# Attention, routed experts and a gated network on one core: the gate table stored from its own layout and gathered among the experts, and a projection that runs three blocks behind

## The chip, the core and the metric

The kernel runs on one core of a Trainium2 chip. Five engines share the work: PE (TensorE, the matrix engine, which loads weights on a path of its own beside the matmuls), DVE (VectorE), ACT (ScalarE), POOL (GpSimd) and SP (SyncE, which here only issues DMAs). Each runs its own list of instructions in order, and they wait for each other by semaphores. The metric is the time of one execution on the device in microseconds, the median of several runs.

## What is computed

Three layers over 3072 tokens (4 batches of 768) of width 384. The first is a gated linear attention with 8 heads. The second picks one of 8 experts for each token and multiplies the result by the expert's probability, the gate. The third multiplies two projections with each other and projects the product back.

```python
# experts
logits = xn @ en.T / tau
expert_idx = np.argmax(logits, axis=1)
...
gate_w = probs[np.arange(N), expert_idx]
...
    h = np.maximum(x[mask] @ w1[e], 0.0)
    out[mask] = gate_w[mask, None] * (h @ w2[e])
# last layer
a = x @ w_a
b = x @ w_b
return (a * b @ w_out).astype(np.float32)
```

The gate is a factor of each token's row, and the last layer is quadratic in its input, so the kernel leaves the gate out of both and multiplies the final row by the gate's square.

## The kernel before

All matrices are float32 and are multiplied as a sum of three products of high and low parts (hi x hi, hi x lo, lo x hi). ACT makes the high part of each operand, DVE the low part.

**Stages.** The attention and the routing logits run to about 185 us. The routing follows: DVE and PE sort the tokens by expert. DVE writes `token` (which token stands at each place of the sorted order), `out_row` (the row of the output) and `gate` (the gate of each token, 128 partitions by 24 columns, in the tokens' own order). The experts run from 208 to 429 us, the last layer from 429 us to the end.

**The experts.** They work in groups of up to 432 sorted tokens (eight groups in this data). For each group PE computes `up` (72 matmuls, L858), then the first third of `down` (24, L869), then the transposes of the *next* group's tokens (12, L846), and then the other two thirds (48). POOL fetches the tokens of a group from `xd` in memory by four indirect DMAs (`gather_x`, L470) into `xin`; the DMAs of a group may start when the group before has been transposed out of `xin`. They need `source`, the index lists of groups 1 to 14, which SP loads by 14 small DMAs (L367). SP then loads the experts' weights group by group (L373, L353).

**The last layer.** It takes the sorted tokens in six units `u` of 512 tokens and for each runs over twelve blocks `f` of 128 of the 1536 hidden columns. `features(u, f)` (L917) is 18 matmuls of 512 columns into two of banks 0 to 3, one for each of a and b. ACT copies a (L671), DVE multiplies it with b (L1238), ACT makes the high part (L675) and DVE the low part (L1242) of the product. `project(u, f)` (L934) is 12 matmuls of 384 columns, three for each of four tiles of 128 tokens, which add into banks 4 to 7 over all twelve f. Two buffers of split products are used in turn, and PE's order is features(f), project(f - 1). When a unit is complete, ACT multiplies tiles 0 and 1, and DVE tiles 2 and 3, by the squared gate, and POOL writes each tile's rows to the output by an indirect DMA (L495).

**The gate.** The squared gate is needed in the sorted order. After the experts, PE transposes `gate` (L899), DVE copies it to `gate_rows` (L1253), SP stores that as a table in memory with one DMA (L392), and POOL gathers it back in the sorted order with 24 indirect DMAs of 128 elements (L489) into `gate_by_place`. They are the last on POOL before the output's writes. The squared gate is first used after the first unit.

## Time and profile before

| what | us |
|---|---|
| timed runs | 897.88, 899.81, 901.41 |
| median | 899.81 |
| profiled execution | 896.92 |
| its span, first to last instruction | 895.4 |
| PE busy in the span | 853.8 (95%) |
| DVE, ACT, POOL busy | 358.8, 318.0, 109.9 |

The mean clock granted to PE over the span is 0.975 of full speed. The profile is one execution; PE's busy time counts pipelined matmuls whose ends are modelled, so neighbours overlap (a matmul of 512 columns shows as 0.39 us while the next starts 0.23 us after it). A line such as "PE bank L917 x18" in the chain of waits is a run of 18 matmuls, and its time is the true pace.

### The profile page before, as it was taken

What the parts mean: (1) busy time and instruction counts of PE and PEld (TensorE: products, weight loads), DVE (VectorE), ACT (ScalarE), POOL (GpSimd) and SP (SyncE); (2) the same over time, 40 slices, a digit from 0 to 9 for tenths busy, and PEclk for the clock granted to TensorE, in tenths of its full rate; (3) what the DMA queues carried; (4) which work ended last, traced back from release to release, by engine and by line L of the source; (5) the groups of instructions that cost most, each with busy time, mean ns of one, the idle gap of its engine ahead of it and who ended that gap; (6) DMA issues with size and microseconds to landing.
All of it is one profiled execution on the core that took longest, in us unless ns stands there. A gap on an engine that the chain in (4) does not pass through costs nothing.

```text
span 895.4 us, 13716 instructions
## 1 busy us (share of the span) xinstructions
PE 853.8 (95%) x5069; PEld 783.1 (87%) x5070; DVE 358.8 (40%) x622; ACT 318.0 (36%) x611; POOL 109.9 (12%) x151
## 2 busy tenths in 40 slices
PE   5999999938999999999979999999999999999996
PEld 5999999927999999999858888888888888888885
DVE  5555555476544644445515232222223222222221
ACT  5555554414544544444414222122222212222121
POOL 2111111012111101100460010010010001001001
PEclk9999999957999999999989999999999999999999
DMA  9665655124745344431000000000000000000000
GB/s 233 197 168 164 176 164 185 45 98 87 256 141 172 88 158 151 135 100 70 2 1 1 1 35 1 1 36 1 1 18 18 1 1 36 1 1 35 1 1 35
DMA packets 34966, 67.50 MB, mean 75 GB/s; under 512 B 12207, under 2 KB 24556, under 8 KB 33772
## 3 DMA queue, kind: packets, MB, share of 16 engines
q1 hardware_dynamic: 23660, 46.48, 17.9%
q0 software_dynamic: 4352, 11.03, 3.8%
q10 hardware_dynamic: 6912, 9.44, 3.0%
q8 instruction: 25, 0.41, 0.2%
q14 instruction: 17, 0.14, 0.1%
HBM read 57.46 MB, written 9.47 MB: 75 GB/s over the span
## 4 chain that ended last, share of the span: by engine, by line
PE 94%; DVE 3%; issue 1%; ACT 1%; POOL 0%; DMA 0%; SPq 0%; DVEq 0%
PE bank L917 34%; PE bank L934 17%; PE bank L858 12%; PE bank L869 12%; PE bank L777 4%; PE bank L743 3%; PE bank L716 3%; PE bank L780 2%; PE bank L773 2%; PE bank L792 2%; PE bank L751 1%; PE bank L846 1%; PE bank L732 1%; POOL out L495 0%; DVE in_low L1114 0%
## 5 line engine op out<-in xcount | busy, mean ns | idle before, releaser
L917 PE MATMUL bank<-x_hi,wab_lo 128*128 128x512 f32 x432 | 170.8, 395 | 2.0 <-issue 2.0
L917 PE MATMUL bank<-yT_lo,wab_hi 128*128 128x512 f32 x432 | 170.5, 395 | 1.5 <-issue 1.5
L917 PE MATMUL bank<-x_hi,wab_hi 128*128 128x512 f32 x432 | 169.0, 391 | 0.8 <-issue 0.8
L1238 DVE TENSOR_TENSOR h<-bank,a_sb 128x512 f32<-128x512 f32 x72 | 49.9, 693 | 276.6 <-ACT a_sb L671 257.1
L671 ACT ACTIVATE a_sb<-bank 128x512 f32<-128x512 f32 x72 | 43.1, 599 | 286.2 <-PE bank L917 271.9
L917 PEld LDWEIGHTS bank<-x_hi,wab_lo 128*128 128x128 f32 x432 | 81.6, 189 | 21.1 <-issue 4.1
L934 PE MATMUL bank<-wout_hi,h_hi 128*128 128x384 f32 x288 | 97.4, 338 | 0.7 <-DVE h_lo L1242 0.7
L934 PE MATMUL bank<-wout_lo,h_hi 128*128 128x384 f32 x288 | 97.0, 337 | 0.3 <-issue 0.3
L934 PE MATMUL bank<-wout_hi,h_lo 128*128 128x384 f32 x288 | 97.2, 338 | 0.0
L917 PEld LDWEIGHTS bank<-yT_lo,wab_hi 128*128 128x128 f32 x432 | 81.6, 189 | 17.5 <-issue 1.8
L917 PEld LDWEIGHTS bank<-x_hi,wab_hi 128*128 128x128 f32 x432 | 81.7, 189 | 15.8 <-issue 0.4
L495 POOL DMA_INDIRECT out<-out_sb,out_row x24 | 23.4, 975 | 404.5 <-ACT out_sb L690 399.0
L1242 DVE TENSOR_TENSOR h_lo<-h,h_hi 128x512 fp32r<-128x512 f32 x72 | 50.0, 694 | 50.3 <-ACT h_hi L675 46.8
L1171 DVE SCALAR_TENSOR_TENSOR h_lo<-bank,h_hi 128x432 fp32r<-128x432 f32 x64 | 38.7, 605 | 78.4 <-ACT h_hi L608 77.9
L858 PE MATMUL bank<-x_hi,w_hi 128*128 128x384 f32 (+1 forms) x192 | 66.9, 349 | 1.4 <-DVE x_lo L1161 1.4
L858 PE MATMUL bank<-x_lo,w_hi 128*128 128x384 f32 (+1 forms) x192 | 66.6, 347 | 0.0
L858 PE MATMUL bank<-x_hi,w_lo 128*128 128x384 f32 (+1 forms) x192 | 66.6, 347 | 0.0
L869 PE MATMUL bank<-h_hi,w_hi 128*128 128x384 f32 (+1 forms) x192 | 66.5, 346 | 0.0
L869 PE MATMUL bank<-h_lo,w_hi 128*128 128x384 f32 (+1 forms) x192 | 65.9, 343 | 0.0
L869 PE MATMUL bank<-h_hi,w_lo 128*128 128x384 f32 (+1 forms) x192 | 65.9, 343 | 0.0
L675 ACT ACTIVATE h_hi<-h 128x512 fp32r<-128x512 f32 x72 | 45.5, 633 | 55.2 <-DVE h L1238 53.7
L934 PEld LDWEIGHTS bank<-wout_hi,h_hi 128*128 128x128 f32 x288 | 54.3, 188 | 4.5 <-DVE h_lo L1242 1.4
(178 smaller groups left out, 1355.7 us busy)
## 6 DMA issues: line engine op xcount, KB each, us to landing
w_raw<-in_w SPq DMA_DIRECT2D x8, 1536.0 KB, 6.8
w_raw<-in_w SPq DMA_DIRECT2D x32, 384.0 KB, 3.2
qk_all<-in_chan SPq DMA_DIRECT2D x48, 192.0 KB, 3.3
tok<-in_tok SPq DMA_DIRECT2D x24, 192.0 KB, 3.6
tok<-in_tok ACTq DMA_DIRECT2D x24, 192.0 KB, 3.5
wab_raw<-in_wab SPq DMA_DIRECT2D x24, 192.0 KB, 3.8
xd<-xst ACTq DMA_DIRECT2D x24, 192.0 KB, 3.5
wout_raw<-in_wout SPq DMA_DIRECT2D x1, 1536.0 KB, 6.5
```

The costliest lines, as they stand in the source:

```text
L671: act.activation(a_sb[i][:, :], bank[2 * i][:, :], ACT.Copy).then_inc(a_copied, 1)
L675: act.activation(h2_hi[i][:, :], h2[i][:, :], ACT.Copy).then_inc(h2h, 1)
L716: last_op = pe.matmul(bank[1][:, P * a:P * a + P], sp[i][:, a, :, :].rearrange("p h d -> p (h d)"), tri[:, :], start=True, stop=True)
L743: last_op = pe.matmul(bank[2 + half][:, P * a:P * a + P], kT[bb][rows, a, :], qT[bb][rows, a, :], start=True, stop=True)
L777: last_op = pe.matmul(y_bank[:, head], masked[i][:, half, a, :], tok[bb][:, 0, head], start=False, stop=True, skip_group_check=True)
L858: last_op = pe.matmul(bank[f % 4][:, 0:n], w[:, k, cols], x[:, k, 0:n], start=(k == 0 and w is w1_hi and x is x1_hi), stop=(k == KM - 1 an ...
L869: last_op = pe.matmul(bank[4 + m][:, 0:n], w[:, f, P * m:P * m + P], h[:, f, 0:n], start=(f == 0 and w is w2_hi and h is h1_hi), stop=(f = ...
L917: last_op = pe.matmul(bank[2 * i + m][:, :], w[:, KM * m + k, cols], moving, start=(k == 0 and w is wab_hi and x is not None), stop=(k == ...
L934: last_op = pe.matmul(bank[4 + t][:, 0:DM], h[:, cols], w[:, f, :], start=(f == 0 and h is h2_hi[i] and w is wout_hi), stop=(f == FB2 - 1 ...
L1171: dve.scalar_tensor_tensor(out=h1_lo[:, f, 0:TW], in0=bank[f % 4][:, 0:TW], scalar=0.0, in1=h1_hi[:, f, 0:TW].bitcast(fp32), op0=ALU.max, ...
L1238: dve.tensor_tensor(h2[i][:, :], bank[2 * i + 1][:, :], a_sb[i][:, :], ALU.mult).then_inc(h_ready, 1)
L1242: dve.tensor_tensor(h2_lo[i][:, :], h2[i][:, :], h2_hi[i][:, :].bitcast(fp32), ALU.subtract).then_inc(h2l, 1)
```

## The change

The gate. SP stores `gate` directly, without transpose and copy, with one DMA for each group of four columns; each writes 512 single elements of 4 bytes to the table, right after the loads of `source`. POOL's 24 gathers of the gate move to the place between the tokens of group 1 and those of group 2.

The projection. `LAG` is 3: PE's order is features(n), project(n - 3), with n counted through over all units, and there are four buffers for each of the high and low parts. The results of a unit are taken in block 2 of the next one, by ACT for tiles 0 and 2 and by DVE for 1 and 3. After the last features and project(68), the last three projections are run tile by tile, and each tile has its own semaphore, on which ACT or DVE waits.

```diff
@@ sync
+        sp_eng.wait_ge(gate_ready, 1)
+        for c in range(C):
+            sp_eng.dma_start(gate_table.rearrange("(b c p) o -> p c (b o)", b=B, c=C)[:, c, :], gate[:, c * B:c * B + B],
+                             allow_slow_non_contiguous=True).then_inc(gate_stored, 16)
...
-        sp_eng.wait_ge(gate_copied, 1)
-        sp_eng.dma_start(gate_table.rearrange("(b c p) o -> c b (p o)", b=B, c=C),
-                         gate_rows[:, :]).then_inc(gate_stored, 16)
@@ gpsimd
         gather_x(1)
+        pool.wait_ge(row_ready, 1)
+        pool.wait_ge(gate_stored, 16 * C)
+        for i in range(TILES):
+            pool.indirect_dma_start(out=gate_by_place[:, i:i + 1], out_offset=None, in_=gate_table,
+                                    in_offset=bass.IndirectOffsetOnAxis(ap=out_row[:, i:i + 1], axis=0)).then_inc(gate_gathered, 16)
         pool.wait_ge(later_loaded, 16 * (NT - 2))
...
-        pool.wait_ge(row_ready, 1)
-        pool.wait_ge(gate_stored, 16)
-        for i in range(TILES):
-            pool.indirect_dma_start(out=gate_by_place[:, i:i + 1], out_offset=None, in_=gate_table,
-                                    in_offset=bass.IndirectOffsetOnAxis(ap=out_row[:, i:i + 1], axis=0)).then_inc(gate_gathered, 16)
@@ scalar (step and results; vector alike, with tiles 1 and 3)
-                if not (first and f < 2):
-                    act.wait_ge(o_done, n - 1)
-                act.activation(h2_hi[i][:, :], h2[i][:, :], ACT.Copy).then_inc(h2h, 1)
-                if f == 0 and not first:
-                    results(u - 1, u == 1)
+                if n >= H2:
+                    act.wait_ge(o_done, n - LAG)
+                act.activation(h2_hi[n % H2][:, :], h2[i][:, :], ACT.Copy).then_inc(h2h, 1)
+                if f == LAG - 1 and u:
+                    results(u - 1)
...
-        results(C - 1)
+        for t in (0, 2):
+            act.wait_ge(last_done[t], 1)
+            result(C - 1, t)
@@ tensor
-        pe.wait_ge(gate_ready, 1)
-        pe.transpose(bank[7][0:TILES, 0:P], gate[:, :], ident[:, :]).then_inc(gateT_done, 1)
...
-        features(0, 0)
-        for u in range(C):
-            for f in range(1, FB2):
-                features(u, f)
-                project(u, f - 1)
-            if u + 1 < C:
-                features(u + 1, 0)
-            project(u, FB2 - 1)
+        for n in range(C * FB2):
+            features(n // FB2, n % FB2)
+            if n >= LAG:
+                project(n - LAG)
+        for t in range(B):
+            for f in range(FB2 - LAG, FB2):
+                if t == 0:
+                    pe.wait_ge(h2l, C * FB2 - FB2 + f + 1)
+                last_op = project_tile(f, C * FB2 - FB2 + f, t)
+            last_op.then_inc(last_done[t], 1)
@@ vector
-        dve.wait_ge(gateT_done, 1)
-        dve.tensor_copy(gate_rows[:, :], bank[7][0:TILES, 0:P]).then_inc(gate_copied, 1)
```

POOL's instructions from the routing on, before: L470 is `gather_x`, of which the tokens of group 0 take the index `token` and those of groups 1 to 7 the index `source` (four each).

```order
L470 DMA xin<-xd,token 128x384 x4
L475 TENSOR_LOAD tiles_used
L475 ISA x2
L470 DMA xin<-xd,source 128x384 x28
L482 COMPARE_AND_BRANCH
```

And with the change:

```order
L473 DMA xin<-xd,token 128x384 x4
L478 TENSOR_LOAD tiles_used
L478 ISA x2
L473 DMA xin<-xd,source 128x384 x4
L484 DMA gate_by_place<-gate_table,out_row 128x1 x24
L473 DMA xin<-xd,source 128x384 x24
```

The 24 gathers of the gate now stand ahead of the tokens of groups 2 to 7; they stood behind all of them, just ahead of the output's writes.

SP's instructions between the last load of `source` and the first of the experts' weights (w_raw), before:

```order
L367 DMA source<-token_table 128x4x1
L379 TENSOR_LOAD tiles_used
L379 ISA x2
L380 UNCONDITIONAL_BRANCH
L381 COMPARE_AND_BRANCH
L371 ISA
L371 TENSOR_LOAD tile_expert
L371 ISA x2
L373 ISA
L373 DMA w_raw<-in_w 128x3072
```

And with the change:

```order
L368 DMA source<-token_table 128x4x1
L373 DMA gate_table<-gate 128x4x1 x6
L385 TENSOR_LOAD tiles_used
L385 ISA x2
L386 UNCONDITIONAL_BRANCH
L387 COMPARE_AND_BRANCH
L377 ISA
L377 TENSOR_LOAD tile_expert
L377 ISA x2
L379 ISA
L379 DMA w_raw<-in_w 128x3072
```

Six stores of 128x4 single elements have come in between; the single store of rows, `gate_table<-gate_rows 6x4x128`, which was SP's last DMA, is gone.

PE at the end of the program, before: the last matmul of features(71), then what stands there for projections 70 (h_hi_192) and 71 (h_hi_193), twelve matmuls each, of which the first three of each are shown.

```order
L917 MATMUL bank<-x_hi_199,wab_lo 128x512
L934 MATMUL bank<-wout_hi,h_hi_192 128x384
L934 MATMUL bank<-wout_lo,h_hi_192 128x384
L934 MATMUL bank<-wout_hi,h_lo_194 128x384
...
L934 MATMUL bank<-wout_hi,h_hi_193 128x384
L934 MATMUL bank<-wout_lo,h_hi_193 128x384
L934 MATMUL bank<-wout_hi,h_lo_195 128x384
```

And with the change, from the last three matmuls of projection 68 (h_hi_191) on, through tile 0 of projections 69 to 71 (h_hi_192, 193 and 194):

```order
L929 MATMUL bank<-wout_hi,h_hi_191 128x384
L929 MATMUL bank<-wout_lo,h_hi_191 128x384
L929 MATMUL bank<-wout_hi,h_lo_195 128x384
L929 MATMUL bank<-wout_hi,h_hi_192 128x384
L929 MATMUL bank<-wout_lo,h_hi_192 128x384
L929 MATMUL bank<-wout_hi,h_lo_196 128x384
L929 MATMUL bank<-wout_hi,h_hi_193 128x384
L929 MATMUL bank<-wout_lo,h_hi_193 128x384
L929 MATMUL bank<-wout_hi,h_lo_197 128x384
L929 MATMUL bank<-wout_hi,h_hi_194 128x384
L929 MATMUL bank<-wout_lo,h_hi_194 128x384
L929 MATMUL bank<-wout_hi,h_lo_198 128x384
```

Two projections stood behind the last features, and four do now; the last three go tile by tile, nine matmuls a tile.

## Rows read from the trace of the kernel before

**Rows 1.** The page: PE's granted clock in 40 slices, in tenths.
```profile
PEclk9999999957999999999989999999999999999999
```

**Rows 2.** Stretches: length, busy (instructions) PE, PEld, DVE, ACT, POOL, clock, DMA.
```profile
434.00:444.00 10.00, 10.00 (x49) 8.67 (x48) 5.60 (x8) 4.46 (x9) 7.69 (x7) 1.00 0.01 0
...
464.00:468.00 4.00, 2.40 (x5) 1.12 (x4) 0.00 (x0) 0.00 (x0) 1.52 (x2) 0.50 0.02 0
...
700.00:885.00 185.00, 184.97 (x893) 162.71 (x891) 44.89 (x67) 40.61 (x67) 7.77 (x8) 1.00 0.03 9
```

**Rows 3.** The chain of waits, 395 to 475 us: start, us, what.
```profile
452.12 4.12 PE bank L917 x18
...
461.61 1.14 issue
...
474.01 1.16 PE bank L917 x5
```

**Rows 4.** POOL's timeline, first and last gate gather; DMA queues, 434 to 468 us.
```profile
434.29 0.94 POOL L489 DMA_INDIRECT gate_by_place<-gate_table,out_row  x1 [63.17 <-DMA gate_table<-gate_rows]
...
464.88 0.95 POOL L489 DMA_INDIRECT gate_by_place<-gate_table,out_row  x1 [0.30 <-issue]
...
q8 instruction: 1, 0.02, 0.2%
```

**Rows 5.** SP's timeline in three stretches: start, us, line, DMAs in a row.
```profile
8.01 1.79 SPq L287 DMA_DIRECT2D wab_raw<-in_wab  x4
...
202.36 16.59 SPq L367 DMA_DIRECT2D source<-token_table  x14
220.65 0.35 SPq L373 DMA_DIRECT2D w_raw<-in_w  x1
...
431.52 0.92 SPq L392 DMA_DIRECT2D gate_table<-gate_rows  x1
```

**Rows 6.** DMA queues from 204 to 218 us: packets, MB, share of 16 engines.
```profile
q1 hardware_dynamic: 5910, 0.02, 22.6%
```

**Rows 7.** Timelines of POOL (tokens of groups 0 and 3) and DVE (group 1).
```profile
201.59 1.33 POOL L470 DMA_INDIRECT xin<-xd,token  x1 [0.30 <-DVE tile_wide L1150]
...
254.18 0.95 POOL L470 DMA_INDIRECT xin<-xd,source  x1 [20.80 <-PE bank L846]
...
258.61 0.94 POOL L470 DMA_INDIRECT xin<-xd,source  x1 [0.30 <-issue]
...
230.83 1.95 DVE L1161 TENSOR_TENSOR x_lo<-bank,x_hi 128x384 fp32r<-128x384 f32 x4
```

**Rows 8.** The chain of waits, 225 to 270 us; PE's timeline at 206 us.
```profile
236.94 12.48 PE bank L858 x72
...
253.58 1.31 PE bank L846 x12
254.89 8.33 PE bank L869 x48
...
206.11 0.90 PE L846 MATMUL bank<-ident,xin 128*128 128x128 f32 x3 [1.85 <-DMA xin<-xd,token]
```

**Rows 9.** Stretches around the start of the experts, columns as in rows 2.
```profile
196.00:202.00 6.00, 0.46 (x4) 0.11 (x2) 5.24 (x27) 0.00 (x0) 3.54 (x4) 0.50 0.25 70
...
208.00:212.50 4.50, 4.10 (x13) 4.11 (x14) 1.82 (x8) 2.02 (x4) 1.93 (x3) 0.50 0.75 158
```

**Rows 10.** The chain of waits, 870 us to the end.
```profile
876.64 2.10 PE bank L934 x12
878.74 4.14 PE bank L917 x18
...
885.67 2.37 PE bank L934 x12
...
888.92 0.97 POOL out L495
...
892.76 0.97 POOL out L495
```

More of the change, by code:

```diff
@@ L188, in attention_moe_ffn @@
     h2 = [sb(f"h2{i}", [P, U]) for i in range(2)]
[L189 to L190 removed]
+    h2_hi = [sb(f"h2_hi{i}", [P, U], fp32r) for i in range(H2)]
+    h2_lo = [sb(f"h2_lo{i}", [P, U], fp32r) for i in range(H2)]
     out_sb = sb("out_sb", [P, B, DM])
@@ L268, in attention_moe_ffn @@
     ab_done, o_done = map(sem, ("ab_done", "o_done"))
+    last_done = [sem(f"last_done{t}") for t in range(B)]
     STATES = B + TILES - (B - 1)
@@ L662, in _, with step @@
         group(final, last=True)
-        def step(u, first=False, last=False):
+        def step(u):
             for f in range(FB2):
@@ L672, in step, with result, results @@
                 act.wait_ge(h_ready, n + 1)
[L673 to L678 removed]
+                if n >= H2:
[3 more added lines that the diff above has]
+                    results(u - 1)
+                if u == 0 and f + 2 < FB2:
                     wout_high(f + 2)
[L680 removed]
+                if u == 0 and f + AHEAD < FB2:
                     wab_high(f + AHEAD)
[L682 to L691 removed]
+                if u + 1 < C and LAG <= f < LAG + KM:
+                    x2_high(u + 1, (u + 1) % 2, f - LAG)
+        def result(u, t):
+            if u:
+                act.wait_ge(out_written[t], u * 16)
+            act.activation(out_sb[:, t, :], bank[4 + t][:, 0:DM], ACT.Copy,
+                           scale=gate2[:, u * B + t:u * B + t + 1]).then_inc(o_ready[t], 1)
+        def results(u):
+            act.wait_ge(o_done, u * FB2 + FB2)
+            for t in (0, 2):
+                result(u, t)
         wout_high(0)
@@ L695, in _ @@
         wab_high(AHEAD - 1)
-        step(0, first=True)
+        step(0)
         act.wait_ge(row_ready, 2)
         for u in range(1, C):
-            step(u, last=u == C - 1)
-        results(C - 1)
+            step(u)
+        for t in (0, 2):
+            act.wait_ge(last_done[t], 1)
+            result(C - 1, t)
     @block.tensor
@@ L919, in features, with project_tile, project @@
             last_op.then_inc(ab_done, 1)
-        def project(u, f):
-            i = f % 2
-            pe.wait_ge(h2l, u * FB2 + f + 1)
+        def project_tile(f, n, t):
+            cols = slice(P * t, P * t + P)
+            for h, w in ((h2_hi[n % H2], wout_hi), (h2_hi[n % H2], wout_lo), (h2_lo[n % H2], wout_hi)):
+                last_op = pe.matmul(bank[4 + t][:, 0:DM], h[:, cols], w[:, f, :],
+                                    start=(f == 0 and h is h2_hi[n % H2] and w is wout_hi), stop=(f == FB2 - 1 and h is h2_lo[n % H2]))
+            return last_op
+        def project(n):
+            u, f = divmod(n, FB2)
+            pe.wait_ge(h2l, n + 1)
             if u == 0:
                 pe.wait_ge(woutl, f + 1)
-                if f == 0:
-                    pe.wait_ge(gate_copied, 1)
             elif f == 0:
@@ L931, in project @@
             for t in range(B):
-                cols = slice(P * t, P * t + P)
-                for h, w in ((h2_hi[i], wout_hi), (h2_hi[i], wout_lo), (h2_lo[i], wout_hi)):
-                    last_op = pe.matmul(bank[4 + t][:, 0:DM], h[:, cols], w[:, f, :],
-                                        start=(f == 0 and h is h2_hi[i] and w is wout_hi), stop=(f == FB2 - 1 and h is h2_lo[i]))
+                last_op = project_tile(f, n, t)
             last_op.then_inc(o_done, 1)
-        features(0, 0)
-        for u in range(C):
-            for f in range(1, FB2):
-                features(u, f)
-                project(u, f - 1)
-            if u + 1 < C:
-                features(u + 1, 0)
-            project(u, FB2 - 1)
+        for n in range(C * FB2):
[8 more added lines that the diff above has]
+            last_op.then_inc(last_done[t], 1)
     @block.vector
@@ L1262, in _ @@
             step(u)
-        results(C - 1)
+        for t in (1, 3):
+            dve.wait_ge(last_done[t], 1)
+            result(C - 1, t)
 def kernel(q, k, v, f_logit, moe_expert_emb, moe_tau, moe_w1, moe_w2, moe2_w_a, moe2_w_b, moe2_w_out):
```

42 lines of the change are left out of this document (16 added, 26 removed).

## The prediction, made before the changed kernel was run

> **What bounds the kernel now.** The profiled execution took 896.92 us and its span is 895.4 us, 1.5 us of it outside; the median of the three timed runs is 899.81, so the sum below is made against 896.92 and the difference is then put on 899.81. I read the page first: PE's clock row is at 9 in nearly every slice, and low only around slices 8 and 9 (the routing, 180 to 214 us) and at slice 20 (448 to 470 us) [rows 1]. The chain of waits then says that from 202 us on PE is the chain, so only three things can move the end: a gap in PE's stream, the tail after PE's last matmul, and anything that makes PE wait for something new. In the last stage, PE is busy 184.97 of 185 us and nothing stalls it [rows 2]; a block there is 18 feature matmuls (4.12 us) and 12 projection matmuls (2.10 us), 6.22 us.
>
> There is one exception. From 457.8 to 468.4 us PE has gaps that the trace calls "issue" (no semaphore), and its clock is granted at 0.50, the lower level of 1.2 GHz [rows 2, 3]. Features(4) begins at 452.12 and features(6) at 474.01: 21.89 us for two blocks that cost 2 x 6.22 = 12.45 elsewhere, so 9.4 us are lost. POOL issues its 24 gate gathers from 434.29 to 465.83 [rows 4], and the gaps end 2.6 us after the last one. It is the only place of the last 420 us where the gathers run, and the only one where PE stalls. I take the gathers, and not chance, as the cause, with doubt: the first 23 us of them left PE alone.
>
> **The change, part by part.**
>
> *The gate table's store.* Before, one DMA of rows (0.92 us of SP), whose end released POOL 2.8 us after its issue [rows 4, 5]. Now six DMAs of 512 single elements each, behind the 14 source loads, which have the same shape (128 partitions, 4 single elements) and hold SP from 202.36 to 218.95 [rows 5]. The gate is there by 210, so SP doesn't wait. Issue: the source loads come every 1.19 us, but most of that is reading a register for each; plain DMAs go out every 0.45 us (four in 1.79 us) [rows 5]. Six take 2.7 us by the one row, 7.1 by the other; I take 2.7, since the new ones read no register. The last then starts at 221.25. Engine time of the elements: 5910 packets of the source loads held 22.6% of 16 engines for 14 us, 8.6 ns each [rows 6], so 3072 cost 1.6 us spread over 16 engines. The completion follows 2.8 to 4.5 us after the issue. The table is complete at 224.0 at the earliest, at 224.9 + 4.5 = 229.4 at the slow end; I take 225, close to the early end.
> The row shows one packet for each element, 14 x 512 in all, and issue that isn't held up by them. The Trainium skill, "DMA: Bandwidth & Descriptors", "Rules for kernel authors", says the same of a strided last dimension (one descriptor per element, rearrange it), and speaks against this store; by the rows it is cheap all the same. What its "Specifications" says of small writes is the second rival.
>
> *The weights behind it.* SP's next load, w1 of group 1, was issued at 220.65 [rows 5] and moves by 2.7 us (7.1 at the slow end). The low parts of group 1's tokens were ready at 232.78 and the up projection began at 236.94 [rows 7, 8]: 4.16 us of slack. It hides 2.7 and would not quite hide 7.1, but that rest would disappear in the longer wait below.
>
> *The gathers, and what is queued behind them on POOL.* They now stand between the gathers of group 1's tokens (done at 210.5) and those of group 2's. POOL waits at gate_stored, until 225. The 24 take 434.29 to 465.83 and a step of 0.30, 31.8 us [rows 4], so POOL is free at 256.8, and group 2's four gathers begin then and not at 228.4. The fourth starts 4.4 us after the first (254.18 to 258.61) and its rows are with PE 4.5 us after its start in the one place where PE waited for it (201.59 to 206.11); the output's last write, whose start at 892.76 is 2.6 us before the span's end, bounds that from below [rows 7, 10]. I take 4.4 + 3.5: the rows are in at 264.7. PE's last three transposes, at the lower clock, take 0.9 us [rows 8]. So group 2's transposes end at 265.6.
> Who waits: PE, in order, has group 2's transposes between the first and the second third of group 1's down projection, and before they ended at 254.89 (253.58 + 1.31) without any wait [rows 8]. They come 10.7 us late. Everything behind them on PE is its continuous stream, so nothing catches up. With the table at 224.0 and the short landing it is 8.8, at 229.4 and the long one 16.1.
> The clock: PE then stands nearly idle from 253.6 for 11 us. After a thin stretch of 6 us (PE busy 0.46) the clock was at 0.50 and stayed there with PE full until 212.5: 13 matmuls kept it busy for 4.10 us, 0.32 us each against 12.48 / 72 = 0.17 [rows 8, 9]. That is 13 x 0.147 = 1.9 us; zero at the least. The stage gives up 10.7 + 1.9 = 12.6 us (8.8 to 18.0).
> Group 3's gathers start when group 2's tokens are transposed and have a whole group (26 us) again: no second wait.
>
> *The last stage without gathers.* 9.4 us come back if they were the cause. The gate's transpose (0.11 us of PE) and its copy go too.
>
> *Projection three blocks behind.* The same 2160 matmuls in another order. PE waits for nothing in the steady part now [rows 2], so more distance buys nothing there. At its start four features stand in a row, so ACT and DVE have 4.12 us a block instead of 6.22. Each has four instructions a block there: ACT's take 4 x 4.46 / 9 = 2.0 us, DVE's 4 x 5.60 / 8 = 2.8 [rows 2]. They hold, since only half of the eight wait for each other. At the seams between the six units the results have a whole feature block, 4.1 us, as before. I put this at nothing; if all eight ran one after the other, each of the first three blocks would lose 4.8 - 4.1 = 0.7 us, 2 us in all.
>
> *The tail.* Before: features end at 882.88, the last projection waits for ACT and DVE (2.8 us, PE has 2.10 of other work) and ends at 885.67 + 2.37 = 888.04; then the products with the gate, and four writes issued from 888.92 on, the last at 892.76 [rows 10]. Now the features end two projections earlier, at 882.88 - 4.20 = 878.68. Four projections follow, 8.41 us, plus 0.27 of pipeline end: 887.35. The last high-low pair is ready 2.8 us after the features, and PE reaches it after 2.10 + 6 x 0.175 = 3.15 us, so no wait. By tiles, the first ends 4.7 us before the last and the writes go out every 1.6 us, so only the last is behind PE's end: 887.35 + 0.9 (before: 888.04 to 888.92) = 888.2 against 892.76. The gain is 4.5 us.
>
> **Sum.** +12.6 - 9.4 - 0.1 - 4.5 = -1.4 us: 895.5 for a profiled execution, 898.4 put on the median.
>
> **Rivals.**
> *The stall is not the gathers' (slower).* PE's gaps could belong to that place of its own program, where a loop has just given way to straight code. For it: they have no semaphore, and came only after two thirds of the gathers. Against it: one block of instructions (16 KB, one packet) arrived in that stretch, at 451 us, well ahead of the stall [rows 4], and they end with the gathers. Then 9.4 us stay and the change costs 12.6 - 4.6 = +8.0: 907.8. It makes the kernel slower by over 0.5% once 5.9 of the 9.4 us stay.
> The Trainium skill, "Runtime: NRT & Kernel Launch", "Instruction fetch mechanics", says that blocks of 256 instructions are fetched ahead while the current one runs, which would speak against this rival; by that, it is 898.4 again.
> *The single-element writes into memory are slow.* No row has a 4-byte write to memory. Then the table completes late and every microsecond goes straight to PE, because POOL, then PE wait: at 235, which is 10 us later, 898.4 + 10 = 908.4. The gate's former store cost 0.9 us for 30 packets and doesn't speak for it.
> The Trainium skill, "DMA: Bandwidth & Descriptors", "Specifications", has transfers under 512 B done as read-modify-write; it gives no price.
> *The wait on POOL doesn't reach PE.* If the gathers took less time there, the whole 12.6 us could be saved: 885.8. But the tokens of group 2 are needed from 253.6 on, so POOL would have to be through with the gate by about 246, 24 gathers in 21 us after 225, and it took 31.8.
>
> **How the numbers follow.** About 0.5% (4.5 us) is what a measurement of this kernel can tell from no change: faster is under 895.3, slower over 904.3. My forecast 0.60, with its own range 894.6 to 903.8 (the bounds of table, landing and clock); the stall stays 0.24 (903 to 912); slow writes 0.10 (from 904 up); no wait for PE 0.06 (886 to 892). Faster: 0.06 and the forecast's low end 0.09, 0.15. Slower: nearly all of 0.34, 0.33. The range that keeps 8 in 10 leaves out the last case, the top of the two slow ones, and the forecast's lowest end: 894 to 909.
>
> **What would show it.** Right: 24 gathers on POOL from about 225 to 257; PE waiting for the tokens (xin) of group 2 for some 10 us near 254 to 265, then matmuls of 0.32 us for some 4 us; no "issue" gaps in the last stage; the last write issued about 1 us after PE's last matmul. Wrong: gaps again around the thirtieth microsecond of the last stage; the first gate gather long after 225; group 2's transposes without a wait; PE waiting for h_lo or wout_lo in the first blocks of the last stage.

## The result, and the profile after

The changed kernel takes 917.64 us, the median of 4 runs (914.66 to 921.55), against 900.61 for the kernel before (4 runs, 897.88 to 903.55). The ratio is 1.0206, with a 95% interval of 1.0175 to 1.0237: 17 us slower, where 898.4 us and a range of 894 to 909 had been predicted. The profiled execution of the changed kernel took 915.41 us with a span of 914.1; before it was 896.92 and 895.4. The sums below are made on the spans, whose difference is 18.7 us.

The page shows where the low clock sits now. Before there were two dips, at slices 8 and 9 and at slice 20 [rows 1]:

```profile
PEclk9999999958777999999999999999999999999999
```

One slice is 22.9 us. The routing's dip in slice 8 now runs on, at 0.8 and 0.7, through slices 9 to 12, that is to about 297 us, and the last stage has none. So the time is lost among the first expert groups and regained behind them. The chain of waits of the changed kernel, from SP's load of group 1's weights to the second third of that group's down projection (start us, us, what; answers to [rows 8]):

```profile
224.70 23.11 DMA w_raw<-in_w
247.83 0.85 ACT w_hi L512
...
250.53 1.87 DVE x_lo L1170 x4
252.66 13.81 PE bank L865 x63
266.48 2.26 issue
...
283.02 3.80 PE bank L876 x14
286.82 1.31 PE bank L853 x12
288.13 8.33 PE bank L876 x48
```

Two separate things are to be seen. The weights of group 1 were issued at 224.70 and could be converted only from 247.83 on, 23.1 us later. Before it was 7.6 us, from 220.65 [rows 5] to 228.21 (ACT's timeline of the kernel before):

```profile
228.21 1.58 ACT L510 ACTIVATE w_hi<-w_raw 128x768 fp32r<-128x768 f32 x2 [4.50 <-DMA w_raw<-in_w]
```

The up projection (L865) therefore begins at 252.66 instead of 236.94. Then, from 266.48 to 283.02, PE has gaps called "issue", the very kind that stood at 457.8 to 468.4 before [rows 2, 3]. The transposes of group 2 (L853) stand right behind, without any wait, and the chain goes on at 288.13 instead of 254.89 [rows 8].

SP's timeline, then POOL's (start us, us, instruction, and in brackets idle time before it and what ended it; answers to [rows 4, 5]):

```profile
219.75 3.26 SPq L373 DMA_DIRECT2D gate_table<-gate  x6
224.70 0.36 SPq L379 DMA_DIRECT2D w_raw<-in_w  x1
```

```profile
243.58 0.94 POOL L484 DMA_INDIRECT gate_by_place<-gate_table,out_row  x1 [32.31 <-DMA gate_table<-gate]
...
274.64 0.94 POOL L484 DMA_INDIRECT gate_by_place<-gate_table,out_row  x1 [0.30 <-issue]
...
279.65 0.94 POOL L473 DMA_INDIRECT xin<-xd,source  x1 [0.30 <-issue]
```

The six stores were issued in 3.26 us, close to the 2.7 of the forecast, but their end released POOL only at 243.58, not at 225. The 24 gathers then took 32.0 us (31.5 before), and the four of group 2's tokens follow without a pause. PE's gaps end at 283.02, 3.4 us after the start of the last of these 28 indirect DMAs.

Stretches of the changed kernel, columns as in [rows 2]: first the gaps in the experts, then the place of the former gaps, then the steady part of the last stage.

```profile
266.00:283.00 17.00, 9.29 (x22) 5.77 (x21) 2.17 (x3) 1.79 (x3) 11.24 (x12) 0.58 0.31 88
...
464.00:468.00 4.00, 4.00 (x19) 3.31 (x18) 3.06 (x5) 2.00 (x5) 0.00 (x0) 1.00 0.00 0
480.00:900.00 420.00, 420.00 (x2025) 369.82 (x2024) 115.23 (x173) 102.27 (x171) 19.50 (x20) 1.00 0.03 10
```

In 17 us PE ran 22 matmuls, at a clock of 0.58. In the last stage it is never idle. The chain there, from its first matmul, and its end (answers to [rows 3, 10]):

```profile
462.48 16.34 PE bank L922 x72
...
902.24 8.36 PE bank L929 x48
...
911.52 0.97 POOL out L497
```

The four features in a row take 16.34 us (4 x 4.1) without a wait. The tail is as computed: 48 projection matmuls in 8.36 us behind the last features, and the last write 0.92 us behind them. The stage and the tail together, from 462.48 to 914.1, take 451.6 us. Before, from 429.25, the gate's transpose just ahead of the first features, to the span's end at 895.4 [rows 10], it was 466.15: a gain of 14.5 us, of 14.0 predicted (9.4 + 0.1 + 4.5).

The books of the span: +0.75 us for a later start of the experts in this execution, +15.0 for group 1's weights (252.66 against 236.94, less 0.75), +17.5 for the gaps and the low clock in group 1 (252.66 to 288.13 is 35.47 us; 236.94 to 254.89 was 17.95), -14.5 in the last stage. That makes +18.7, the difference of the spans.

### The profile page after: what moved, and what is told of

Same layout as the page of the kernel before. It is cut to its first block, busy times and chain, and to the rows that moved or that the text cites. A ratio compares the mean times of both kernels' runs of the same rounds, so it can differ in the third digit from the quotient of the medians.

```text
span 914.1 us, 13716 instructions
## 1 busy us (share of the span) xinstructions
PE 860.7 (94%) x5068; PEld 789.0 (86%) x5069; DVE 358.9 (39%) x621; ACT 318.6 (35%) x611; POOL 110.1 (12%) x151
## 4 chain that ended last, share of the span: by engine, by line
PE 90%; DMA 3%; DVE 2%; SPq 2%; issue 2%; ACT 1%; POOL 0%; DVEq 0%
PE bank L922 32%; PE bank L929 17%; PE bank L865 11%; PE bank L876 11%; PE bank L784 4%; PE bank L750 3%; PE bank L723 3%; DMA w_raw<-in_w 3%; PE bank L787 2%; PE bank L780 2%; PE bank L799 2%; PE bank L758 1%; PE bank L739 1%; PE bank L853 1%; SPq L367 1%
## 5 line engine op out<-in xcount | busy, mean ns | idle before, releaser
L922 PEld LDWEIGHTS bank<-x_hi,wab_hi 128*128 128x128 f32 x432 | 81.1, 188 | 15.3
L865 PE MATMUL bank<-x_hi,w_hi 128*128 128x384 f32 (+1 forms) x192 | 69.1, 360 | 16.5 <-DVE x_lo L1170 14.3
L865 PE MATMUL bank<-x_hi,w_lo 128*128 128x384 f32 (+1 forms) x192 | 68.5, 357 | 0.3 <-issue 0.3
L865 PE MATMUL bank<-x_lo,w_hi 128*128 128x384 f32 (+1 forms) x192 | 68.4, 356 | 0.0
L610 ACT ACTIVATE h_hi<-bank 128x432 fp32r<-128x432 f32 x64 | 33.9, 533 | 67.5 <-PE bank L865 44.9
```

What stands on the lines that cost most here:

```text
L610: act.activation(h1_hi[:, f, 0:TW], bank[f % 4][:, 0:TW], ACT.Relu).then_inc(h1h, 1)
L865: last_op = pe.matmul(bank[f % 4][:, 0:n], w[:, k, cols], x[:, k, 0:n], start=(k == 0 and w is w1_hi and x is x1_hi), stop=(k == KM - 1 an ...
L922: last_op = pe.matmul(bank[2 * i + m][:, :], w[:, KM * m + k, cols], moving, start=(k == 0 and w is wab_hi and x is not None), stop=(k == ...
```

## The experiments

Two questions were open: what the single-element stores cost and how, and whether the gathers are the cause of PE's gaps, and by what. Each time is compared with the kernel before on the same chip, whose median was 898.25, 899.78, 898.56 or 900.0 us; the one that belongs to it is given where it isn't 898.25. A time without a ratio is one single execution. In some executions, whatever the kernel, PE pauses for 3 to 5 us at the start of the experts (3.0 us at 207.90 in the first kernel below); the single runs are read with that in mind.

### The projection alone

The gate is handled as before; only the distance of three and the tile-by-tile end are kept. Against the changed kernel:

```diff
-        for c in range(C):
-            sp_eng.dma_start(gate_table.rearrange("(b c p) o -> p c (b o)", b=B, c=C)[:, c, :], gate[:, c * B:c * B + B],
-                             allow_slow_non_contiguous=True).then_inc(gate_stored, 16)
...
+        sp_eng.wait_ge(gate_copied, 1)
+        sp_eng.dma_start(gate_table.rearrange("(b c p) o -> c b (p o)", b=B, c=C),
+                         gate_rows[:, :]).then_inc(gate_stored, 16)
```

> The projection three blocks behind with four buffers and the tile-by-tile end alone; the gate is transposed, stored by rows and gathered after the experts as before. Theory (the two parts add up, and the tail is what the prediction said): the last write is issued some 4.5 us earlier and nothing else moves, so 4 to 5 us less than before; the stall of PE in the last stage is still there, from about 457 us on, and costs its 9 us. Rival (the distance of three blocks is what removes the stall): 13 to 14 us less than before.

Measured: 890.99 us, ratio 0.9922 (0.9904 to 0.994), 7.3 us faster. The chain of waits of its profiled execution:

```profile
455.85 4.12 PE bank L924 x18
...
468.96 4.00 PE bank L924 x9
...
475.19 4.12 PE bank L924 x18
...
877.82 8.36 PE bank L931 x48
...
887.10 0.97 POOL out L497
```

The tail ends as in the changed kernel, 4.5 us earlier than the old one would. The gaps are there, and cost 475.19 - 455.85 - 2 x 6.22 = 6.9 us instead of 9.4. They begin later after the first gather (at 462.7; the gathers began at 436.08), 26.6 us against 23.5 before, which leaves less of the run; whether that is the whole reason isn't shown. These 2.5 us and the tail's 4.5 make 7.0 of the 7.3. This is 2.5 us more than the 4 to 5 that were expected. So the projection part is worth a gain of its own, and the loss lies in the gate part.

### The gathers back at their old place

The changed kernel with its 24 gathers behind all tokens again; the single-element stores stay.

```diff
@@ gpsimd, ahead of the tokens of groups 2 to 7
-        for i in range(TILES):
-            pool.indirect_dma_start(out=gate_by_place[:, i:i + 1], ...)
@@ gpsimd, behind them
+        for i in range(TILES):
+            pool.indirect_dma_start(out=gate_by_place[:, i:i + 1], ...)
```

> The changed kernel with the 24 gathers of the gate put back behind all the experts' tokens; the store of single elements stays where the change put it, ahead of the weights of group 1. Theory (the store itself holds up the weights behind it on the same DMA queue, and the stall goes with the gathers): group 1's up projection still starts some 15 us late, no issue gaps near 266 us; the gathers start as soon as the experts' tokens are all fetched, near 385 us, and PE's gaps appear some 23 us after their start, near 410 us, worth 9 us. About 15 + 2 (clock) - 4.5 = 12 us above before, 5 us under the changed kernel. Rival (the gathers in the middle of the load delay the weights): group 1 starts on time, and the time is 4 to 5 us under before.

Measured: 921.48 us, ratio 1.0262 (1.0243 to 1.0281), 23.2 us slower than before, where some 12 had been expected. The chain of waits, up to 260 us:

```profile
224.19 21.93 DMA w_raw<-in_w
...
250.97 9.13 PE bank L865 x43
```

POOL's timeline at the first of group 7's tokens, behind which the gathers follow, and then a stretch (columns as in [rows 2]):

```profile
381.46 0.94 POOL L473 DMA_INDIRECT xin<-xd,source  x1 [22.00 <-PE bank L853]
```

```profile
393.00:419.00 26.00, 9.88 (x40) 7.73 (x38) 3.30 (x5) 3.25 (x6) 18.68 (x20) 0.65 0.13 31
```

The wait for the weights is the same as in the changed kernel, so it comes from the stores and not from the gathers. Here the table had been complete for long, so POOL went straight from the last tokens, issued from 381.46 on, to the gathers, which ended at 417.5. The gaps went with them: none near 266 us, and PE busy for 9.88 of 26 us from 393 on. This kernel pays 14.0 us for the weights (250.97 against 236.94). Its span is 23.5 us longer than before, and its last stage gains the same 14.5 as the changed kernel's: so about 24 us are left. Of these 1.7 are the lower clock behind the wait (the 72 matmuls take 14.16 us instead of 12.48), and some 22 are the gathers'.

### The store made of rows

The changed kernel with its table in another order: gate columns are written so that each partition's 24 values are one row of 96 bytes, one DMA stores them, and four small DVE operations turn `out_row` into the place in this table.

```diff
-        for c in range(C):
-            sp_eng.dma_start(gate_table.rearrange("(b c p) o -> p c (b o)", b=B, c=C)[:, c, :], gate[:, c * B:c * B + B],
-                             allow_slow_non_contiguous=True).then_inc(gate_stored, 16)
+        sp_eng.dma_start(gate_table.rearrange("(p i) o -> p (i o)", p=P), gate[:, :]).then_inc(gate_stored, 16)
...
-                                    in_offset=bass.IndirectOffsetOnAxis(ap=out_row[:, i:i + 1], axis=0)).then_inc(gate_gathered, 16)
+                                    in_offset=bass.IndirectOffsetOnAxis(ap=gate_row[:, i:i + 1], axis=0)).then_inc(gate_gathered, 16)
```

> The changed kernel with the table in another order: one DMA stores each partition's 24 gates as one run of 96 bytes, and DVE works out the matching index in four small operations. The 24 gathers stay between the tokens of groups 1 and 2. Theory (4-byte writes to memory are slow, 96-byte runs are not): the table is complete by about 224 us and group 1's weights are on time, so the 15 us wait goes; the gathers run from about 224 to 256, PE shows issue gaps from about 247 us, and group 2's transposes come 10 to 13 us late as the prediction worked out: about before + 12.6 - 4.6 - 9.4 = before - 1, up to before + 5 if gaps and the wait add up. Rival (the six stores are not what is slow): as the changed kernel, before + 17.

Measured: 909.53 us, ratio 1.0125 (1.009 to 1.0161): still 11.3 us more than before, where the changed kernel had 17.0 more than its own measurement of before. The expectation had been between 1 us less and 5 us more than before. POOL's timeline, then the chain:

```profile
221.87 0.94 POOL L484 DMA_INDIRECT gate_by_place<-gate_table,gate_row  x1 [11.36 <-DMA gate_table<-gate]
...
256.61 0.95 POOL L473 DMA_INDIRECT xin<-xd,source  x1 [0.30 <-issue]
```

```profile
228.58 5.75 PE bank L876 x33
234.33 0.33 issue
...
261.37 13.98 PE bank L865 x64
...
279.51 1.31 PE bank L853 x12
```

The table is complete at 221.87, earlier than the forecast's 225, and POOL is free from 252.55 on: this is the situation that the forecast had taken for granted. The weights are in time. But PE has gaps from 234.33 to 261.37, and the transposes of group 2 end at 280.82, 25.9 us later than before [rows 8]. They don't wait for their tokens even here: the gaps delay PE by more than the gathers delay the tokens. So the sum's largest term, 10.7 us for the tokens, described a wait that the gaps would hide, and the gaps, booked as -9.4, cost 26 us in this place.

### The gathers spread out

As above, and the gathers go out in six lots of four, each behind the tokens of a group 2 to 7:

```diff
+            for i in range((j - 2) * TILES // (FULL - 2), (j - 1) * TILES // (FULL - 2)):
+                pool.indirect_dma_start(out=gate_by_place[:, i:i + 1], out_offset=None, in_=gate_table,
+                                        in_offset=bass.IndirectOffsetOnAxis(ap=gate_row[:, i:i + 1], axis=0)).then_inc(gate_gathered, 16)
```

> As rows_store, with the gathers cut into six lots of four, each behind the tokens of one of the groups 2 to 7, so POOL never issues more than eight indirect DMAs in a row. Theory (PE stalls only after some 23 us of unbroken gathers): no gaps on PE anywhere, no group's tokens late, and the tail of the change: before - 9.4 - 4.6 = 14 us less than before, about 886. Rival (what counts is the number of gathers, or their 4-byte rows, whenever they are issued): gaps appear at the fifth or sixth lot, and 5 to 9 us of the gain are lost.

Measured: 885.17 us (882.93 to 887.89), ratio 0.9864 (0.9842 to 0.9887). This is the fastest version, 13.1 us under before; the changed kernel was 17.0 above, so some 30 us lie between the two. The chain, and a stretch of the last stage (columns as in [rows 2]):

```profile
236.70 12.48 PE bank L865 x72
...
254.65 8.32 PE bank L876 x48
```

```profile
430.00:860.00 430.00, 430.00 (x2068) 377.99 (x2067) 125.13 (x187) 110.36 (x186) 19.45 (x20) 1.00 0.03 10
```

The same 24 gathers, at the same pace within a lot, cost nothing here: with the tokens they make lots of eight (10 us), with 15 to 19 us in between. Group 2's transposes end at 254.65, as before (254.89), and no gap is left in the last stage.

### Twice and half the gathers at the old place

The kernel before, with 48 gathers (the second 24 into a spare tile), and with 12 (the gates of the other half are left out and stand in from the first half).

```diff
@@ twice
+        for i, into in [(i, into) for into in (gate_by_place, gate_again) for i in range(TILES)]:
+            pool.indirect_dma_start(out=into[:, i:i + 1], out_offset=None, in_=gate_table,
...
@@ half
-        for i in range(TILES):
+        for i in range(TILES // 2):
```

> The kernel before with 48 gathers of the gate in a row: the 24 are repeated into a spare tile that nothing reads. Theory (PE is disturbed for as long as an unbroken run of gathers lasts, once it has started): gaps from about 457 us until some 3 us after the last gather, near 500 us, so the last stage is longer than before by another 25 to 30 us. Rival (one disturbance of a fixed length): gaps end near 468 us as before, and the time is that of before.

> The kernel before with 12 gathers in a row and not 24; the other half of the gates is left out (the first half is used twice), so the rows of the output are scaled by wrong gates. Theory (it takes a long unbroken run): 12 gathers are over after 16 us, before the gaps of any last-stage run began (23 to 26 us after the first gather), so no gaps and 9 us less than before. Rival (the gaps belong to that place of PE's program): gaps at 457 us as before.

Measured: 935.34 us with 48, 888.99 with 12 (before 899.78). With 12 the last stage has no gap, each block of 6.22 us following the last. With 48 the chain reads from 459 to 502 us in this way:

```profile
488.82 2.21 issue
491.03 0.59 PE bank L918
491.62 2.21 issue
...
502.94 1.39 PE bank L918
```

One matmul every 2.8 us, at its worst, and the last long gap ends at 501.5, 5 us after the start of the last gather (496.57). 24 more gathers last 30 us and cost 35.6 (25 to 30 had been expected). This settles the direction: PE's gaps grow with the length of the run of gathers, and don't belong to a place in PE's program. The gaps grow too as the run goes on, from 0.4 us at 459 to mostly 2.2 us from 471 on.

### Rests in the run of gathers

The kernel before, with POOL waiting for features after each lot of four. The first variant asks for block i/4, which had nearly always been done; the second for block i/2.

```diff
@@ short rests
+            if i % 4 == 0 and i:
+                pool.wait_ge(ab_done, i // 4)
@@ longer rests
+            if i % 4 == 0 and i:
+                pool.wait_ge(ab_done, i // 2)
```

> The kernel before, its 24 gathers in lots of four, each lot waiting for one more feature block, so POOL rests about 1 us in every 6. Theory A (a backlog that needs an unbroken run): no gaps, 9 us less than before. Theory B (what counts is the number of gathers, or their share of the time over some 25 us): gaps appear after about the 18th gather, some 28 us after the first, and the time is within 3 us of before.

> The kernel before, its 24 gathers still in the last stage but in lots of four, each lot waiting for two more feature blocks, so POOL issues for 5 us in every 12 and rests for 7. Nothing else differs. Theory (an unbroken run of some 12 to 26 us is needed, and a rest of a few microseconds ends it): no gaps on PE, and 7 to 9 us less than before. Rival (the number of gathers counts): gaps at the fifth or sixth lot and less than 5 us gained.

Measured: 897.24 us with the short rests (before 899.78), and 889.8 with the longer ones, ratio 0.9897 (0.9865 to 0.9928), 8.8 us of 898.56. In the first, the rests that were meant weren't there: POOL met no wait for 20 gathers and then one (POOL's timeline, then the chain at the same place):

```profile
465.73 0.94 POOL L491 DMA_INDIRECT gate_by_place<-gate_table,out_row  x1 [2.95 <-remote]
```

```profile
464.58 0.68 PE bank L936
...
465.30 6.84 PE bank L919 x18
```

So neither of the two theories was tested by the first 20, but the one rest tells something. The gaps began at 459.57 as ever, ended at 465.3, during this rest of 3 us, and didn't come back during the last four gathers: only the lower clock is left (6.84 us for 18 matmuls instead of 4.12). In the second, the first eight go unbroken, the others in lots of four after 5 to 7 us of rest, and there is no gap at all. One line in POOL's stream gives back 8.8 us of the 9.4 that were seen to be lost.

### Wide rows instead of single words

The kernel before, whose 24 gathers fetch rows of 384 bytes from another table (the gates are thereby replaced by other numbers).

```diff
-            pool.indirect_dma_start(out=gate_by_place[:, i:i + 1], out_offset=None, in_=gate_table,
+            pool.indirect_dma_start(out=wide_rows[:, i, :], out_offset=None, in_=wide_table,
```

> The kernel before with each of the 24 gathers in the last stage fetching rows of 384 bytes (96 elements of another table) and not single elements; the gates are left out, what takes their place is the first element of each row, so the output is scaled wrongly. Theory (any unbroken run of indirect DMAs disturbs PE, whatever it moves): gaps from about 457 to 468 us as before, the time of before within 3 us. Rival (only gathers of 4-byte elements do it): no gaps, 9 us less.

Measured: 899.22 us against 898.56, with gaps from 459.0 to 470 as before. Rows of 384 bytes and of 4 bytes do the same, in this single execution; so the gaps go with the unbroken run of indirect DMAs and not with the small size of what they fetch.

### Three stores, one store, and six stores elsewhere

The spread version, with further stores of 512 single elements each into a spare table that nobody reads. The first two stand right behind the row store, ahead of group 1's weights; the third behind the last weights of the experts, ahead of the loads of `wout`.

```diff
@@ three (one: range(1); six: range(C), ahead of the loads of wout)
+        for c in range(C // 2):
+            sp_eng.dma_start(spare_table.rearrange("(b c p) o -> p c (b o)", b=B, c=C)[:, c, :], gate[:, c * B:c * B + B],
+                             allow_slow_non_contiguous=True).then_inc(spare_stored, 16)
```

> The spread version with three further stores of 512 single elements each behind its row store, into a table that nothing reads: half of the changed kernel's single-element stores, at the same place ahead of group 1's weights. Theory (each 4-byte write to memory has its price and the weights queue behind them): the weights of group 1, which landed some 19 us late with six stores, are about 9.5 us late, 4.2 of it slack, so group 1's up projection starts about 5 to 6 us late (7 with the clock) and the time is that of spread plus 5 to 8. Rival (a fixed wait, or the turnaround of the writes, whatever their number): 15 us late, as with six.

> As half_store, with one further store of 512 single elements and not three. Six stores made the weights of group 1 land some 19 us late, three some 16. Theory A (a price for each element above a start-up): about 14 us late, group 1's up projection some 10 us late. Theory B (memory takes in some hundreds of single writes at once, and only what goes beyond has to be waited for): one store is absorbed, group 1 starts within 3 us of its time, and the time is that of spread.

> The spread version with all six stores of single elements into a table that nothing reads, issued behind the last expert's weights and ahead of the two loads of the last stage's second matrix (wout), which is first used some 38 us later. Theory (the price of the stores is only what queues behind them): the first load of wout lands some 19 us late, in time, PE is not disturbed, and the time is that of spread within 3 us. Rival (the writes hold up the memory or the core itself): PE or ACT waits somewhere, 10 us or more above spread.

Measured: 896.58 us with three (before 898.56), 892.81 with one, 885.79 with six in the late place (before 900.0 for both, itself a single execution). The chain with three:

```profile
222.37 22.30 DMA w_raw<-in_w
...
249.52 12.54 PE bank L871 x62
```

The chain with one:

```profile
243.13 2.23 issue
245.36 14.32 PE bank L871 x72
```

SP's timeline with six in the late place, and the issues from 395 to 418 us (last figure: us to landing):

```profile
395.27 3.14 SPq L397 DMA_DIRECT2D spare_table<-gate  x6
...
416.36 0.35 SPq L401 DMA_DIRECT2D wout_raw<-in_wout  x1
```

```profile
wout_raw<-in_wout SPq DMA_DIRECT2D x1, 768.0 KB, 21.8
```

From issue to ACT's first conversion, w1 (the first weights of group 1) takes 6.1 us in the spread version, 16.0 with one store, 22.3 with three and 23.1 with six (the changed kernel). One store costs about 10 us of that, three and six 16 and 17. Counted from the issue of the first single-element store, it is 18.1, 25.5 and 28.1 us. By either count the price isn't proportional to the elements; the first 512 carry most of it. So both theories of the expectations fail: three stores cost 11 us over the spread version (each against its own before), not 5 to 8, and one store wasn't absorbed. With one store PE loses only 2.2 us of waiting (the profile names no releaser there; it ends with the conversions of w1) and 1.8 of clock, as that execution's experts began at 215.17, 7.5 us later than in the spread version, and w1 had more slack. In the late place the load of `wout` behind the stores lands after 21.8 us too, but PE, which needs it only in the last stage, doesn't notice: 885.79 is within 1 us of the spread version. So the harm is done by what is queued behind the stores, not by the stores as such.

### The distance of the projection

The spread version with a distance of one, two buffers, and only the last projection tile by tile.

```diff
-    LAG = 3
+    LAG = 1
```

> The spread version with the projection one block behind and two buffers, as before, but the last projection still tile by tile, each with its own semaphore. It tells what the distance of three is worth. By the prediction's working: features(71) ends as in the kernel before, the last pair is ready 2.8 us later, tile 0 ends 0.5 us after that and the four writes follow at 1.28 us each, so the last is issued 0.5 + 0.9 + 3 x 1.28 = 5.2 us after the pair; with the distance of three it was 8.36 + 0.9 us after features that end 4.2 us earlier, or 5.1 us after the features' end here. The difference is 2.8 + 5.2 - 5.1 = 2.9 us above spread. Rival (the steady part gains from the distance too): more than 5 us above spread.

Measured: 888.75 us, ratio 0.9872 (0.9836 to 0.9907); the spread version is at 0.9864 by its own comparison, and the medians differ by 3.6 us. The end of the chain with a distance of one, then with three:

```profile
874.53 4.14 PE bank L922 x18
...
886.97 0.97 POOL out L497
```

```profile
868.77 8.36 PE bank L929 x48
...
878.05 0.97 POOL out L497
```

From the end of the last features to the last write it is 8.30 us with one and 9.28 with three, but with three two more projections (4.20 us) stand in that time: 3.2 us for the distance. The steady part gains nothing from it, as the forecast said: from the first features to the end of the last it is 444.06 us with one, and 439.75 + 4.20 = 443.95 with three. The two ratios alone can't tell this from nothing; the two traces do. The rest of what separates these two executions arose before the last stage, which began 5.6 us later with one.

## Why the prediction was wrong

By its steps:

- **The store of single elements, and the weights behind it: the step that failed first.** The issue was right (3.26 us for 2.7). The engine time of 8.6 ns an element, taken from the loads of `source` [rows 6] as having the same shape, held only at first. The packets of SP's queue in the changed kernel, from 219.75 to 223 us and from 223 to 240 (packets, MB, share of 16 engines):

```profile
q1 hardware_dynamic: 2807, 0.01, 43.7%
...
q1 hardware_dynamic: 1086, 0.43, 96.3%
```

  The first 2807 took 0.437 x 16 x 3.25 / 2807 = 8.1 ns each. Six such stores make 3168 packets, as the version with the late place shows, so some 2100 of the 2807 are the stores' and the others still those of `source`. Of the next 1086, 1051 are single elements and 35 are packets of the weights (0.43 MB), and their mean of 241 ns mixes the two; from 223 to 230 us there are only single elements, 925 of them, with a share of 105.4%: 1.054 x 16 x 7 / 925 = 128 ns each. So about two thirds of the writes went at the pace of the reads, and the last third took some 16 times as long. The loads of `source` *read* single elements from memory; these *write* them. No row of before had such a write, and the text said so in its second rival, with 0.10 for it. That rival's table at 235 was still 9 us early (243.6), and its path was not the one: it sent the delay through POOL and the tokens, and the delay came through SP's queue, to the weights issued behind the stores. The forecast had costed these weights only by the issue (2.7 us of 4.16 us slack), so at nothing. They were issued 4.0 us late and usable 19.6 us late (247.83 against 228.21), and PE's up projection began 15.0 us late by them.
- **The stall: right cause, and a term put at nothing without a reason.** That the gathers cause PE's gaps was taken as likely, and twice, half and spread gathers show it. But then -9.4 us was only half of the entry, and of what came in the experts this is the larger part. If the gathers stall PE where they are, they stall it where they go, and no term and no rival asked what they would do in the experts. They did more there: 17.5 us in the changed kernel (with the lower clock behind the wait for the weights), 26 with the table in time, against 9.4 in the last stage. The rival against it ("the stall is not the gathers'", 0.24) was wrong in its cause, and it too would have left the stall at 9.4.
- **The tokens of group 2.** +10.7 us for PE waiting on xin, and 1.9 for the clock. The wait never came. In the changed kernel the transposes at 286.82 found their tokens ready, since PE was later still, and in the version with the store of rows, where all of the forecast's premises hold, it was the same. The steps up to POOL's release were right there (24 gathers in 31 us, tokens behind them), but PE wasn't on time to wait.
- **The projection and the tail.** Right: no wait in four features in a row, nothing in the steady part, the tail of 8.36 us and the last write 0.9 us behind PE. 14.5 us were gained in the last stage, of 14.0.
- **The signs named at its end.** "The first gate gather long after 225" and "group 2's transposes without a wait" were named as signs of being wrong, and both are what the trace shows.

In sum: predicted +12.6 - 9.4 - 0.1 - 4.5; came +32.5 in the experts and -14.5 behind them, with 0.75 us of a later start. Had only the store been dear, its 15.0 us and some 1.7 for the clock would have stood against 14.5 gained, about 2 us above before and inside the range (an estimate from the changed kernel and the one with late gathers). Had only the gathers stalled PE, the time would have been that of the version with the store of rows, 11.3 us above before and just above the range. Both came, and the tokens' wait with its clock, the 12.6 us that the forecast had in their place, did not.

The Trainium skill, "DMA: Bandwidth & Descriptors", "Rules for kernel authors", which the prediction set aside for the store (one descriptor per element, rearrange it), was the better guide: rearranged into rows of 96 bytes, the same table was complete 2.8 us after the issue. The Trainium skill, "DMA: Bandwidth & Descriptors", "Queues, rings and completion order", states that a DMA's semaphore increment lands only after every earlier write of that DMA engine. That fits weights which came late behind small writes, but it isn't all: in the version with three stores the weights' own packets were slow (47 in 15 us, below), so the data were late, and no run here shows what the rule adds to that.

## What to carry to other kernels

A price read from a load didn't hold for a store of the same shape: cost a store of single elements from a store, or make rows of it, and ask first what is queued behind it. When a wait or stall is ascribed to some work and that work is moved, the stall belongs into the sum twice, once where it leaves and once where it arrives. Long unbroken runs of indirect DMAs on POOL can be broken into lots of four to eight with 5 us or more between them; at either place this removed PE's gaps, and moved with the tokens' lots it gave the fastest kernel here, 885.17 us.

## What the runs showed of the hardware

- **A long unbroken run of indirect DMAs on POOL slows PE to a crawl after a while.** In a run of 24 (one every 1.25 us, 31 us in all) PE's gaps begin 22.6 to 26.6 us after the first one in the last stage (five kernels), 22.9 in the changed kernel, 15.3 in the one with late gathers and 12.5 in the one with the store of rows, counted from the first in the unbroken run. They end 2 to 5 us after the start of the last one, or with a rest of 3 us. In between PE runs one to a few matmuls between gaps that are mostly 0.2 to 2.3 us long (up to 7 us with late gathers), and the mean granted clock of these stretches is 0.50 to 0.65. Runs of 12 (16 us) in the last stage and of 8 (10 us) in the experts never did it. What sets the beginning isn't known: neither a fixed time nor a fixed number of matmuls (63 to 125) fits. From the first indirect DMA to the first gap the DMA engines were busy for 0.02 of the time in the last stage before, and for 0.69 and 0.46 in the two kernels with the early beginnings; but it was 0.64 in the changed kernel, with 22.9 us, so that alone doesn't set it either. Nor is the mechanism. The packets of instructions don't explain it: one came at 451 us before and one at 247 in the changed kernel, ahead of the gaps, none came during the gaps with 48 gathers, and the one that fell among the gaps with the store of rows (between 244 and 248 us) came 10 us after they had begun. PE isn't the only one hit: with late gathers ACT once stood idle for 11.3 us, the last 5.8 of them after PE's last matmul before it. The rests show what ends it, not what it is.
- **Single-element writes hold up the load behind them by 10 to 17 us, much less than in proportion to their number.** With three stores their packets are over by 222 us, there is none at all from 222 to 225, and then the weights only trickle. The packets of q1 from 224 to 239 us there:

```profile
q1 hardware_dynamic: 47, 0.58, 87.7%
```

  47 packets in 15 us, 0.877 x 16 x 15 / 47 = 4.5 us of engine time each, and mostly 350 to 450 GB/s from 241 to 246. The engines count as busy and move little. That they wait for the writes' end at the memory is the nearest reading, but argued, not shown; nor is it known why the first 512 elements cost most.
- **The distance from issue to use decides what such stores cost.** The same six stores cost 15 us of PE's time at 220 us and none at 395.
